# Four equal units of 1008 tokens in a fused attention and feed-forward kernel on one core

**Trace summary.** One profiled execution on the slowest core, in us unless ns is written; L12 is line 12 of the kernel. 1 busy time (PEld: TensorE's weight loads), 2 busy tenths in 40 slices (PEclk: granted clock), 3 DMA queues, 4 the chain that ended last, 5 costly groups with the idle time before them and its releaser, 6 DMA issues.

```text
span 1602.5 us, 23158 instructions
## 1 busy us (share of the span) xinstructions
PE 1567.7 (98%) x9234; PEld 1512.7 (94%) x9234; DVE 1038.1 (65%) x1088; ACT 877.3 (55%) x1024; POOL 236.4 (15%) x281
## 2 busy tenths in 40 slices
PE   8999999998999999999999999999999999999999
PEld 7999999998899999999999999999999999999998
DVE  6797797676655578467557846755674673466264
ACT  5775664754635764654565455457545545753442
POOL 4130230123210022112012211201211000000000
PEclk9999999999999999999999999999999999999999
DMA  6899999998898767777877677787777678776665
GB/s 203 339 362 356 341 350 345 356 313 280 307 338 291 231 225 247 234 237 272 267 231 236 229 239 239 268 270 239 235 226 235 209 275 270 227 224 224 222 224 189
DMA packets 124074, 424.89 MB, mean 265 GB/s; under 512 B 13120, under 2 KB 19264, under 8 KB 121920
## 3 DMA queue, kind: packets, MB, share of 16 engines
q1 hardware_dynamic: 117424, 413.98, 75.9%
q10 hardware_dynamic: 6544, 9.44, 1.6%
HBM read 346.95 MB, written 76.41 MB: 264 GB/s over the span
## 4 chain that ended last, share of the span: by engine, by line
PE 89%; DVE 5%; DMA 2%; ACT 2%; issue 1%; SPq 0%; DVEq 0%; ACTq 0%
PE a_ps L923 20%; PE a_ps L901 20%; PE b_ps L901 15%; PE b_ps L923 15%; PE a_ps L830 3%; PE a_ps L852 3%; PE t_ps L768 2%; PE t_ps L787 2%; PE t_ps L800 2%; PE t_ps L852 2%; PE b_ps L852 2%; DMA xa_dram<-probs 2%; PE b_ps L830 1%; DMA ring<-w_dram 1%; DVE probs L1311 0%
## 5 line engine op out<-in xcount | busy, mean ns | idle before, releaser
L923 PE MATMUL a_ps<-sp_hi,ring 128*128 128x432 f32 (+1 forms) x1280 | 287.3, 346 | 0.0
L901 PE MATMUL a_ps<-xc_hi,ring 128*128 128x432 f32 (+1 forms) x1280 | 286.1, 345 | 0.0
L1422 DVE TENSOR_TENSOR sp_lo<-gq,sp_hi 128x1728 fp32r<-128x1728 f32 (+3 forms) x130 | 192.9, 1503 | 115.7 <-ACT sp_hi L1106 115.1
L923 PEld LDWEIGHTS a_ps<-sp_hi,ring 128*128 128x128 f32 x1280 | 231.2, 189 | 7.3
L901 PEld LDWEIGHTS a_ps<-xc_hi,ring 128*128 128x128 f32 x1280 | 229.7, 188 | 8.1
L923 PE MATMUL b_ps<-sp_hi,ring 128*128 128x432 f32 (+1 forms) x960 | 214.5, 345 | 0.0
L901 PE MATMUL b_ps<-xc_hi,ring 128*128 128x432 f32 (+1 forms) x960 | 214.1, 345 | 0.0
L901 PE MATMUL a_ps<-xc_lo,ring 128*128 128x432 f32 (+1 forms) x640 | 194.7, 351 | 3.8 <-ACT gq L1132 3.0
L923 PE MATMUL a_ps<-sp_lo,ring 128*128 128x432 f32 (+1 forms) x640 | 182.0, 348 | 3.4 <-DMA ring<-w_dram 3.2
L1106 ACT ACTIVATE sp_hi<-gq 128x1728 fp32r<-128x1728 f32 (+3 forms) x130 | 157.7, 1234 | 39.0 <-PE a_ps L923 18.9
L923 PEld LDWEIGHTS b_ps<-sp_hi,ring 128*128 128x128 f32 x960 | 172.6, 188 | 5.4
(11 more groups left out here) (178 smaller groups left out, 2350.2 us busy)
## 6 DMA issues: line engine op xcount, KB each, us to landing
ring<-w_dram SPq DMA_DIRECT2D x560, 512.0 KB, 4.3
w_dram<-w_stage SPq DMA_DIRECT2D x32, 1024.0 KB, 5.9
w_dram<-ring SPq DMA_DIRECT2D x48, 512.0 KB, 5.3
w_raw<-weights SPq DMA_DIRECT2D x16, 1024.0 KB, 5.9
v_stage<-vP SPq DMA_DIRECT2D x30, 288.0 KB
k_stage<-kT SPq DMA_DIRECT2D x29, 288.0 KB, 4.5
q_sb<-qT SPq DMA_DIRECT2D x29, 288.0 KB, 5.0
xa_dram<-probs SPq DMA_DIRECT2D x28, 288.0 KB, 4.9
```

Source lines behind the costliest of these rows:

```text
L901: last = nc.tensor.matmul(bank[:, half, 0:th], ring[:, place_of(n), at:at + P], xc_of((xc_hi, xc_lo, xc_hi)[way], th)[:, j, k, :], start=( ...
L923: last = nc.tensor.matmul(bank[:, m, 0:th], ring[:, place_of(n), at:at + P], split_of((sp_hi, sp_lo, sp_hi)[way], th, turn, 2 * c + half), ...
L1422: nc.vector.tensor_tensor(dst, src, hi, ALU.subtract).then_inc(dlo_ready, 1)
```

**Starting point.**

- median of 3 runs: 1605.09 us (1602.95 to 1607.26)
- the profiled execution's own time: 1604.34 us
- its span, mean granted clock: 1602.5 us, 0.998
- TensorE busy: 1567.7 us (98%), 9234 matmuls
- TensorE busy in 200 to 280 us: 74.9 of 80 us
- TensorE busy in 380 to 400 us: 15.4 of 20 us
- TensorE busy in 900 to 1200 us: 300.0 of 300 us
- VectorE, ScalarE, GpSimd busy: 1038.1, 877.3, 236.4 us
- DMA traffic: 424.9 MB, mean 265 GB/s
- ring loads of weights: 560 of 512 KB, 4.3 us each from issue to landing

**Reference program.**

```python
# q, k, v: (8 batches, 8 heads, 576, 64)
k_p = k.reshape(B, H, 72, 8, D).mean(axis=3)          # v_p likewise
scores = scale * np.matmul(q, k_p.transpose(0, 1, 3, 2))
scores = scores - np.max(scores, axis=-1, keepdims=True)
attn = np.exp(scores)
attn = attn / (np.sum(attn, axis=-1, keepdims=True) + 1e-09)
x = np.matmul(attn, v_p)                               # -> (4608 tokens, 512)

h = x @ w_in                                           # layer 1: 512 -> 2048
r = np.maximum(h, 0.0)
x = (s * (r * r) + b) @ w_out                          # 2048 -> 512
h = x @ w2_in                                          # layer 2
out = (h * (1.0 / (1.0 + np.exp(-h)))) @ w2_out
```

**Change tried.** The units become four of 2 x 504 tokens. The first stage has 8 attention jobs besides the 4 at the start, the first two units 8 each, the third 4. Every phase has 3 operand places. Buffers are shared to make room: the transposed probabilities hold one head at a time, so that `values0` now comes before `turn1`; after the first stage the keys (`k`), the values (`v`) and the attention output (`x`) of a job lie in one buffer, `v_stage`, and the values are fetched two slots after the previous job's last turn. The jobs of the first stage take exp straight from PSUM with the row sum accumulated on ScalarE, as the odd ones of the first four did, in place of a subtraction and a sum on VectorE. The input of the first unit is loaded in two halves. The last output chunk is copied in two parts, the first as soon as its half is done, and stored by two queues.

```diff
-HALVES = (288,) + (432,) * 4
+HALVES = (504,) * 4
...
-PLACES = tuple(min(6, SPLIT_COLUMNS // (4 * th)) for th in HALVES)
+PLACES = 3
+SPLIT_COLUMNS = 4 * PLACES * TM
...
-TURN_NAMES = ("scores", "sub", "exp", "sum", "norm", "turn0", "lo0", "turn1", "lo1", "values0", "add0", "values1", "add1")
+TURN_NAMES = ("scores", "sub", "exp", "sum", "norm", "turn0", "lo0", "values0", "add0", "turn1", "lo1", "values1", "add1")
+FETCH = 2
...
-FIRST_UP = (2, 3)
+FIRST_UP = (4, 4)
+FIRST_PAIRS = PAIRS + sum(FIRST_UP)
 FIRST_TURNS = (
-    (2, 2, 3, 4, 6, 8, 8, 11, 12, 13, 13, 15, 15),
-    (17, 21, 21, 22, 23, 26, 29, 31, 32, 34, 34, 36, 37),
...
+    (2, 2, 3, 4, 5, 6, 6, 7, 7, 8, 8, 9, 9),
+    (10, 10, 10, 13, 13, 14, 14, 15, 16, 17, 17, 18, 18),
+    (18, 18, 19, 20, 21, 21, 21, 22, 22, 24, 24, 26, 26),
+    (29, 30, 30, 31, 32, 34, 34, 35, 35, 36, 37, 37, 37),
...
-UNIT_TURNS = (FIRST_TURNS, SEVEN, SIX, SIX, FOUR)
+UNIT_TURNS = (FIRST_TURNS, EIGHT, EIGHT, FOUR)
...
+            table.setdefault((s, slots[-1] + FETCH), []).append(("fetch", t))
...
-        pT_hi = sb("pT_hi", [P, 2 * S], F32R)
-        pT_lo = sb("pT_lo", [P, 2 * S], F32R)
+        pT_hi = sb("pT_hi", [P, S], F32R)
+        pT_lo = sb("pT_lo", [P, S], F32R)
...
-        x_stage = probs[:, 0:S]
+        def x_stage(t):
+            return yb[:, XS_AT:XS_AT + S] if t < FIRST_PAIRS else v_stage[:, S:2 * S]
...
-        steady = dict(even, vp=vp[0:SP, :], pT_hi=pT_hi[0:SP, :], pT_lo=pT_lo[0:SP, :])
+        steady_first = dict(even, direct=True, vp=vp[0:SP, :], pT_hi=pT_hi[0:SP, :], pT_lo=pT_lo[0:SP, :])
+        steady = dict(steady_first, direct=False, k_stage=v_stage[:, 0:S])
...
                 old, (got, _) = before(t), landed(t, k_landed, k_landed_odd, k_landed_third)
-                if old is not None and t != 2:
+                if t >= FIRST_PAIRS:
+                    sp.wait_ge(v_used, t)
+                elif old is not None and t != 2:
                     sp.wait_ge(*keys_pooled(old))
...
                 old, (got, _) = before(t), landed(t, v_landed, v_landed_odd)
-                if old is not None:
+                if t >= FIRST_PAIRS:
+                    sp.wait_ge(*keys_pooled(t))
+                    sp.wait_ge(x_stored, (t - PAIRS) * DMA)
+                elif old is not None:
                     sp.wait_ge(v_used, old + 1)
...
                     elif t >= PAIRS:
-                        pe.wait_ge(plo_ready, 2 * (t - PAIRS) + 1)
+                        pe.wait_ge(x_summed, 2 * (t - PAIRS) + 1)
...
-                    if buf["n"]:
+                    if buf["direct"]:
                         for g in range(GROUPS):
                             n, i = divmod(g, 2 * BANK0)
                             last = nc.scalar.activation(buf["probs"][:, g * SP:(g + 1) * SP],
                                                         bank[:, n, i * SP:(i + 1) * SP], ACT.Exp,
-                                                        bias=rden[:, 1, g:g + 1], scale=EXP_SCALE,
-                                                        accum_out=rowsum[:, 1, g:g + 1])
+                                                        bias=rden[:, buf["n"], g:g + 1], scale=EXP_SCALE,
+                                                        accum_out=stats[:, buf["n"], g:g + 1])
```

More of the change, by code:

```diff
@@ L49 @@
 XORDER = (3, 0, 1, 4, 2, 5, 6)
-XPOS = tuple(XORDER.index(op) for op in range(NPROD))
+FIRST_XORDER = (0, 5, 3, 1, 4, 2, 6)
 SOURCE = (0, 0, 0, 3, 1, 2, 0)
 SPLITS = len(DOWN) + 4
-HIGHS = {
[6 rows of a table removed]
-}
-LOWS = {
[6 rows of a table removed]
-}
-SUMS = {
[4 rows of a table removed]
-}
+HIGHS = {8: [(0, 0, 0)], 15: [(0, 0, 1), (1, 0, 0)], 22: [(1, 0, 1), (0, 1, 0)], 27: [(0, 1, 1)], 30: [(1, 1, 0), (1, 1, 1)],
+         32: [(2, 0, 0)], 34: [(2, 1, 0)], 36: [(3, 0, 0)], 38: [(3, 1, 0)], 40: [(4, 0, 0)], 42: [(4, 1, 0)],
+         44: [(5, 0, 0)], 46: [(5, 1, 0)], 48: [(6, 0, 0)], 50: [(6, 1, 0)]}
+LOWS = {9: [(0, 0, 0)], 16: [(0, 0, 1), (1, 0, 0)], 23: [(1, 0, 1), (0, 1, 0)], 27: [(0, 1, 1)], 30: [(1, 1, 0), (1, 1, 1)],
+        32: [(2, 0, 0)], 34: [(2, 1, 0)], 36: [(3, 0, 0)], 38: [(3, 1, 0)], 40: [(4, 0, 0)], 42: [(4, 1, 0)],
+        44: [(5, 0, 0)], 46: [(5, 1, 0)], 48: [(6, 0, 0)], 50: [(6, 1, 0)]}
+SUMS = {10: [(1, 0, 0)], 17: [(1, 0, 1)], 24: [(1, 1, 0)], 27: [(1, 1, 1), (2, 0, 0)], 31: [(2, 1, 0)], 35: [(4, 0, 0)],
+        37: [(4, 1, 0)], 41: [(6, 0, 0)], 45: [(6, 1, 0)]}
 XCOMBOS = (1, 4, 2, 6)
@@ L99 @@
 FIRST_STORES = (11, 13, 15, 17)
-FIRST_XR = (44, 46, 49, 51, 54, 57, 59)
-XC_FIRST, SP_FIRST, G_FIRST = 14 * HB, 2 * FPIECES * HB, 2 * FS * HB
-assert HALVES[0] == HB
+FIRST_XR = (44, 46, 49, 51, 54, 57)
+FIRST_X = (64, 106)
+SUM_AT, SP_FIRST, G_FIRST = 12 * TM, 2 * FPIECES * HB, 2 * FS * HB
+RAW_AT = G_FIRST + 2 * KC * HALVES[0]
+K_AT = RAW_AT + 2048
+XS_AT = 2 * KC * HB
+assert K_AT + S <= 2 * FS * TM and XS_AT + S <= 2 * KC * TM and SP_FIRST + 2048 <= SPLIT_COLUMNS
 def start_of(s):
@@ L128, in split_count, with operand_order, x_position @@
 def split_count(ph, j, h, part):
-    order = in_order(HIGHS[PLACES[ph // 2]])
+    order = in_order(HIGHS)
     return ph * SPLITS + order.index((j, h, part)) + 1
 def sum_count(ph, j, h, part):
-    order = in_order(SUMS[PLACES[ph // 2]])
+    order = in_order(SUMS)
     return ph * len(order) + order.index((j, h, part)) + 1
-def operand_order(ph):
-    return [(j, h) for j, h, part in in_order(HIGHS[PLACES[ph // 2]]) if part == 0]
+def operand_order():
+    return [(j, h) for j, h, part in in_order(HIGHS) if part == 0]
 def place_of_operand(ph, j, h):
-    order, places = operand_order(ph), PLACES[ph // 2]
+    order = operand_order()
     nth = order.index((j, h))
-    if nth < places:
+    if nth < PLACES:
         return nth, gran(ph - 1, SLOTS - 1) if ph else None
-    return nth % places, gran(ph, SLOTS_UP + 2 * DOWN.index(order[nth - places]) + 1)
+    return nth % PLACES, gran(ph, SLOTS_UP + 2 * DOWN.index(order[nth - PLACES]) + 1)
 def done_count(q, i):
     return q * PLAIN + (i if q else FIRST_ORDER.index(i)) + 1
+def x_position(ph, op):
+    return ph * NPROD + (XORDER if ph else FIRST_XORDER).index(op) + 1
 def use_of(ph, g):
@@ L294, in build @@
         xc_hi_at = nc.sbuf_base
-        xc_hi = sb("xc_hi", [P, max(14 * TM, XC_FIRST + 1024)], F32R)
+        xc_hi = sb("xc_hi", [P, SUM_AT + max(2 * TM, 1024)], F32R)
         xc_lo_at = nc.sbuf_base
-        xc_lo = sb("xc_lo", [P, max(14 * TM, XC_FIRST + 1024)], F32R)
+        xc_lo = sb("xc_lo", [P, SUM_AT + max(2 * TM, 1024)], F32R)
         yb_at = nc.sbuf_base
@@ L300, in build @@
         gq_at = nc.sbuf_base
-        gq = sb("gq", [P, max(2 * FS * TM, G_FIRST + KC * 2 * HB)])
+        gq = sb("gq", [P, 2 * FS * TM])
         sp_hi_at = nc.sbuf_base
-        sp_hi = sb("sp_hi", [P, max(SPLIT_COLUMNS, SP_FIRST + 2048)], F32R)
+        sp_hi = sb("sp_hi", [P, SPLIT_COLUMNS], F32R)
         sp_lo_at = nc.sbuf_base
-        sp_lo = sb("sp_lo", [P, max(SPLIT_COLUMNS, SP_FIRST + 2048)], F32R)
-        k_stage = sb("k_stage", [P, S])
-        v_stage = sb("v_stage", [P, 2 * POOL * D])
+        sp_lo = sb("sp_lo", [P, SPLIT_COLUMNS], F32R)
+        v_stage = sb("v_stage", [P, max(2 * POOL * D, 2 * S)])
         kp = sb("kp", [P, 2 * SP])
@@ L312, in build @@
         pT_hi_at = nc.sbuf_base
-        pT_hi = sb("pT_hi", [P, 2 * S], F32R)
-        pT_lo = sb("pT_lo", [P, 2 * S], F32R)
+        pT_hi = sb("pT_hi", [P, S], F32R)
+        pT_lo = sb("pT_lo", [P, S], F32R)
         ident = sb("ident", [P, P])
-        rowmax = sb("rowmax", [P, 2, GROUPS])
-        rowsum = sb("rowsum", [P, 2, GROUPS])
-        denom = sb("denom", [P, 2, GROUPS])
+        stats = sb("stats", [P, 2, GROUPS])
         rden = sb("rden", [P, 2, GROUPS])
[L320 to L327, removed]
+        small = sb("small", [P, 8])
+        s_col, b_col, size, guess, inverse, root, sign, b_sign = [small[:, n:n + 1] for n in range(8)]
         a_ps = (psum("a_ps0"), psum("a_ps1"))
@@ L336, in over @@
             return nc.alloc_sbuf_tensor_at(name, [P] + shape, dt, offset=at + 4 * columns)
-        w_raw = [over("w_raw0", yb_at, 0, [4, 512]), over("w_raw1", gq_at, G_FIRST + 2 * KC * HB, [4, 512])]
-        w_sum = [over("w_sum0", xc_hi_at, XC_FIRST, [2, 512]), over("w_sum1", xc_lo_at, XC_FIRST, [2, 512])]
+        w_raw = [over("w_raw0", yb_at, 0, [4, 512]), over("w_raw1", gq_at, RAW_AT, [4, 512])]
+        w_sum = [over("w_sum0", xc_hi_at, SUM_AT, [2, 512]), over("w_sum1", xc_lo_at, SUM_AT, [2, 512])]
         w_stage = [over("w_stage0", sp_hi_at, SP_FIRST, [2, GRAN], F32R), over("w_stage1", sp_lo_at, SP_FIRST, [2, GRAN], F32R)]
-        x_stage = probs[:, 0:S]
+        def x_stage(t):
+            return yb[:, XS_AT:XS_AT + S] if t < FIRST_PAIRS else v_stage[:, S:2 * S]
         def x_of(ph):
@@ L405, in buffers @@
                 return third if t == 2 else odd_first if t % 2 else even_first
-            return steady
+            return steady_first if t < FIRST_PAIRS else steady
```

(103 more changed lines are left out.)

27 lines of the change are left out of this document (9 added, 18 removed), and 52 rows, old and new, of tables (EIGHT, FIRST_TURNS, FOUR, HIGHS).

**Forecast.** TensorE was taken to bound the kernel nearly everywhere, except in the small unit that the change removes. The terms 1605 - 12 - 22 + 9 gave 1580 us; 1579 us was predicted, 8 in 10 between 1566 and 1593.

**Effect.** Slower: a run takes 0.75% more time than it did.

The changed kernel takes 1617.31 us (median of 4 runs, 1615.97 to 1618.16) against 1605.12 us before: ratio 1.0075, 95% interval 1.0058 to 1.0093. It is 12 us slower; 1579 us was forecast. The profiled execution spans 1615.2 us, against 1602.5 us before.

The account below looks back on a forecast made before the run.

Parts of the forecast that it names:

- the term of 7 us for new stalls in the first stage: First stage, three more attention pairs, now 8 slots (13 us) apart: 7 us of new TensorE stalls.
- The width term: Matmuls of all units: same columns streamed in fewer, 504-column matmuls at an estimated 226 ns, 1,227 us become 1,215, 12 us less.
- The small unit's waits: Removed small unit: 22 us of its 224.4 us are waits for ring granules and packed attention, nearly all expected back.
- The term of 2 us for buffers and operand places: Three operand places, one buffer for k, v and x, and wider VectorE pieces at phase changes may cost 2 us more.
- The strongest counter-case: Eight packed first-stage pairs stall TensorE 3 us each, eight phases wait 2 to 3 us for operand places: about 1612 us; slower 0.05.

**Why the prediction was wrong.**

The main cause of the 12 us: four units of 1008 tokens need eight attention jobs before the first unit, and eight jobs packed into the first stage stall TensorE. The stage takes 273.9 us from its first product to the unit's first, where it took 233.3. Three more jobs are 11 us of that, as work moved from later; the other 30 us are lost. With the eight-job slot table alone put into the kernel before, that stage took 274.7 us and the kernel 1631.4 us; with five jobs in the changed kernel the stage took 243.5 us and the kernel 1597.3 us.

- The step that failed is the term of 7 us for new stalls in the first stage. Measured are 30 us: 21.5 are waits of TensorE (29.1 us in all, 7.6 before), about 6 are matmuls at the lower clock behind such waits, and 2 are not assigned. The prediction had the right place and counted slots per job (8 slots, 13 us; the table has 8 to 11), but looked at the fetch of keys and at DMA load and did not add up the job's own chain. In one late job of the changed kernel, scores to first transposes alone took 13.4 us in five slots. Taking the row maximum out (1.4 us of VectorE a job) made the stage 12 us shorter; taking also ten exps down to two and searching the slots brought it to 255.6 us and the kernel to 1598.1 us. The same shortening in the kernel before, where jobs are spread, left it at 1606.6 us.
- The busy shares say nothing on that chain. The prediction rested its 7 us on DMA at 0.92 and VectorE at 60 of 80 us; in the same window VectorE is busy 61 of 80 us afterwards. Over the whole stage VectorE was busier before (82% of the time) than after (77%), and so were the DMA engines (0.91 and 0.82). With in-order queues the question is how long a job's operation waits behind others, and how many such steps a job has.
- The clock was left out of the sum. After the 4.1 us wait TensorE's 288-column matmuls stood 240 ns apart, which is the 1.2 GHz level, for 5 us. By the Trainium skill (TensorE: Matmul & The Clock Gate, Part 1) idleness throttles the array to that level; the trace agrees in that each such stretch follows a wait or two close together, though a wait of 3.1 us had none behind it. The changed stage has four such stretches, the old one one. Three lost 1.7 us each and the longest 2.6 us, 7.7 us where it was 1.7: an estimate, half of the time that TensorE worked in them.
- The width term: 12 us were forecast from a line through 133 ns at 288 and 195 ns at 432 columns, which gave 226 ns at 504. The last unit as a whole gives 195.4 ns at 432 and 228.1 ns at 504 (0.452 and 0.453 ns a column), while 288 columns cost 133.3 ns (0.463): the line's slope, 0.43 ns a column, does not hold beyond 432. 1,344 x 133.3 ns + 5,376 x 195.4 ns = 1229.6 us became 5,376 x 228.1 ns = 1226.3 us, 3 us less, or 5.5 us by the 195.7 and 228.0 ns of one half phase. An error of 2 ns was multiplied by 5,376. The Trainium skill (TensorE: Matmul & The Clock Gate, "Wait — 56ns, not 53.3ns?") states 2.5 ns a matmul above the streaming time; by that, an estimate, 3.4 us would be saved, about what was measured, but a matmul would be 11 to 16 ns shorter than measured, least at 288 and most at 504 columns. The measurement decides.
- The small unit's waits: 22 us were forecast to vanish, and 21 did. With a job at 3.5 us (a unit of 432 columns with six jobs took 283.9 us, one with none 262.8) the unit's 224.4 us are 179 of products, 24.5 of jobs and 21 lost, 16 of them as waits in its trace: 7.6 for attention (`probs`, `pT_lo`), 5.2 for operands of the layers that ScalarE or VectorE was still making (`gq`), 3.2 for one ring granule. In exchange the wide units wait 4.4 us where the old ones of 432 columns waited 0.2. The units together took 1300.1 us in place of 1329.3: 3 of products, 16.5 of waits and 10.5 for three jobs fewer (84 matmuls), which is 1 us more than was measured.
- The term of 2 us for buffers and operand places is these 4.4 us, 2.3 of them waits for values that come late through the shared buffer. Three operand places cost no wait.
- The strongest counter-case had eight packed jobs that stall TensorE by 3 us each, and 2 to 3 us in each phase for operand places, 44 us by its own terms. The first half came true (30 us lost with eight jobs), the second did not. That its 1612 us came near is in part luck: in place of waits for operand places stood 9 us that the width gave less than forecast and the 4.4 us in the wide units. It deserved far more than a chance of 1 in 20.

Open: the changed kernel with five jobs in its first stage still takes 10 us more for it than the kernel before (243.5 against 233.3), nearly all of them waits (16.0 us against 7.6). 3 to 5 us of this are a ring granule that VectorE delivers late behind 1008-element operand preparation: with that preparation at 576 elements the wait vanished, the waits were 5.1 us shorter and the stage 3 us, though the median stood still at 1597.3 us. The new order of turns, in which a head's values follow at once on its low part, is a suspect for 5.3 us of waits for `pT_lo` there; the order of turns by itself was not tried. Nor was it tried whether a second PSUM tile for the jobs, which all pass through one, would take the stalls away with the chain as long as it is.

**What to carry to other kernels.**

Before work is packed more tightly ahead of a bound, add up the longest chain of one piece, with the time that each step may stand behind other work in an in-order queue, and compare it with the slots it gets; busy shares say nothing on that. Larger tiles raise what must be ready before the first of them can start, and that part is paid in the stage where the engines are least free. If tighter packing is wanted all the same, shorten the chain first: here 11 us of operations taken out of the chains of eight jobs gave 12 us, and 27 us of other work taken out of the same queue 6 us of the stage, 11 us by the medians.

**What the runs showed of the hardware.**

- A matmul of 504 columns costs 228.1 ns and one of 432 costs 195.4 ns at a granted clock of 1.0, in proportion to columns; one of 288 costs 133.3 ns (36 in 4.80 us in the kernel before), 0.463 ns a column.
- Waits of 2.8, 3.8 and 4.1 us on TensorE in the changed kernel's first stage were followed by 3 to 5 us of matmuls at 240 ns for 288 columns, and so were two waits of 1.9 and 1.6 us close together, and one of 2.5 us in the kernel before; one of 3.1 us was not. After a wait of 4.1 us in the kernel with five jobs and narrow preparation the lower clock held for 9 us while TensorE worked.
- An exp of 72 columns with an accumulated sum took 3 us for ten groups on ScalarE, each exp (0.34 us) with an ACTIVATION_READ_ACCUMULATOR of 0.22 us behind it; without the sum, two operations of 432 and 288 columns took 0.53 and 0.41 us.
